# One PSUM bank per phase for the 128-feature output sum, other pairs of matmuls, and the first chunk mixed by VectorE alone

### What does this kernel compute?

```python
w = weight_gen - np.max(weight_gen, axis=-1, keepdims=True)
w = np.exp(w); w = w / (np.sum(w, axis=-1, keepdims=True) + 1e-09)
x_pad = np.concatenate([np.zeros((B, K - 1, D)), x], axis=1)
x_unf = x_pad[:, idx, :].reshape(B, S, K, H, group)
x = np.einsum('bshk,bskhg->bshg', w, x_unf).reshape(B * S, D)
h = x @ moe_w_in;  x = np.maximum(0.01 * h, h) @ moe_w_out
h = x @ moe2_w_in; x = np.where(h > 0, h, np.exp(np.minimum(h, 0)) - 1) @ moe2_w_out
```

### What does the change do?

1. `y_a` has one bank per phase, taken in turn, into which low and high rows both add; `y_b` has two banks in turn as well. So matmuls of low and high rows on `y_a` no longer stand side by side: the last two high-row ones of a step are paired with low-row matmuls of the up product, the first two low-row ones with its high-row matmuls. Only the last three steps keep the two banks apart. TensorE waits on a semaphore of its own between the high-row and the low-row part.
2. The second MLP's input is made right from the PSUM bank; only MLP 2's output is copied (`ya`). Copies, additions, input making and softmax steps are placed at other steps of a phase.
3. Chunk 0 is mixed by VectorE alone, newest tap first, beginning before the padding rows are there; GpSimd does most of the softmax of chunk 1.
4. In two early steps (`ASIDE`) leaky ReLU writes to `act` rather than back to PSUM. The first 64-feature input is first rounded, and its second copy made from that.

```diff
-        ya = [sb(f"ya{m}", [P, T], f32) for m in (0, 1)]
+        ya = sb("ya", [P, T], f32)
-        y_a = [ps(f"y_a_rows{h}", [P, T]) for h in (0, 1)]
-        y_b = ps("y_b", [P, T])
-        turn = ps("turn", [P, T])
+        y_a = [ps(f"y_a{n}", [P, T]) for n in (0, 1)]
+        y_b = [ps(f"y_b{n}", [P, T]) for n in (0, 1)]
+        turn = y_b[1]
...
                 pe.wait_ge(s_open, g)
+                if down is not None:
+                    dm, step, d = down
+                    low(0)
+                    down_a(dm, step, d, HIGH, 1, 1)
+                    low(1)
+                    down_a(dm, step, d, HIGH, 1, 2).then_inc(s_yahigh, 1)
+                    low(2)
+                    high(0)
+                    low(3)
+                    high(1)
+
+                    pe.wait_ge(s_yahigh, d + 1)
+                    down_a(dm, step, d, LOW, 0, 0)
+                    high(2)
+                    down_a(dm, step, d, LOW, 0, 1)
+                    high(3).then_inc(s_up, 1)
+                    return
...
-                bank = y_a[0] if rows == LOW else y_a[1]
-                return nc.tensor.matmul(bank[:, :], dn[m][rows, f, first:first + P], v[rows, s % HB, HALF[i]],
-                                        start=(f == 0 and n == 0), stop=(f == FT - 1 and n == 2))
+                w, v = ((0, hid_hi), (2 * P, hid_hi), (0, hid_lo))[n]
+                bank, start, stop = d // ST % 2, f == 0 and n == 0 and rows == HIGH, f == FT - 1 and n == 2
+                if d < APART:
+                    stop = stop and rows == LOW
+                elif rows == LOW:
+
+                    bank, start = 1 - bank, d == APART and i == 0 and n == 0
...
+            def down_middle(m, s, d):
+
+                down_a(m, s, d, HIGH, 1, 1)
+                down_a(m, s, d, HIGH, 1, 2).then_inc(s_yahigh, 1)
+
+                pe.wait_ge(s_yahigh, d + 1)
+                down_a(m, s, d, LOW, 0, 0)
+                down_a(m, s, d, LOW, 0, 1)
...
-                down_a(m, s, LOW, 0, 1)
-                down_a(m, s, HIGH, 1, 2)
-
-                down_a(m, s, LOW, 0, 2)
+                down_a(m, s, d, LOW, 0, 2)
                 pe.wait_ge(s_yblow, d + 1)
...
-                    if s == LAG - 1 and dm is not None:
-                        take_y(dm, dc, ph - 1)
                     activation(m, c, g, s)
...
+                    if s == LAG and dm is not None:
+                        take_y(dm, dc, ph - 1)
...
-                    if m == 1 and s in (5, 6) and not (known(c) and c >= CH - 2):
-                        mlp1_input_hi(c + 2, s - 5)
-                    if m == 0 and s in (3, 4) and not (known(c) and c == 0):
-                        mlp2_input_hi(c - 1, s - 3)
+                    if m == 1 and s in (4, 5) and c < CH - 2:
+                        mlp1_input_hi(c + 2, s - 4)
+                    if ph == 1 and s in (3, 4):
+                        mlp2_input_hi(0, s - 3)
+                    if m == 0 and c > 1 and s in (1, 2):
+                        mlp2_input_hi(c - 1, s - 1)
...
                 dve.wait_ge(s_x0, 16)
+                dve.wait_ge(s_soft0, SOFT_STEPS)
+                product(6, prod, 0, J)
+                product(5, prod2, 1, J)
+                product(4, mix, 2, J)
+                product(3, staged_rows, 3, J)
+
                 dve.wait_ge(s_x, x_arrived(0))
-                dve.wait_ge(s_soft, SOFT_STEPS)
-                first_mixing(dve, nc.vector, 0, J - J_POOL, s_termv)
+                product(5, prod2, 0, 1)
+                product(4, mix, 0, 2)
+                product(3, staged_rows, 0, 3)
+
+                dve.wait_ge(s_termv, 7)
+                add(mix, staged_rows)
+                product(2, term4, 0, J)
+                product(1, term5, 0, J)
+
+                dve.wait_ge(s_termv, 8)
+                product(0, staged_rows, 0, J)
+
+                dve.wait_ge(s_termv, 10)
+                add(term4, term5)
+
+                dve.wait_ge(s_termv, 12)
+                add(term4, staged_rows)
```

More of the change, by code:

```diff
@@ L206, in attention_leaky_elu_mlps @@
         LAST = 2 * CH - 1
+        PHASES = [(0, 0), (0, 1), (1, 0)]
+        for n in range(2, CH):
+            PHASES += [(0, n), (1, n - 1)]
+        PHASES += [(1, CH - 1)]
         def input_of(m, c):
@@ L559, in up, with low, high @@
                     return
-                pe.wait_ge(s_open, g)
+                def low(n):
+                    if n < 3:
+                        return up_a(LOW, 1, n)
+                    return up_b(LOW, 1, stop=True)
+                def high(n):
+                    if n < 3:
+                        return up_a(HIGH, 0, n)
+                    return up_b(HIGH, 0, stop=True)
+                pe.wait_ge(s_open, g)
+                if down is not None:
[14 more added lines that the diff above has]
+                    return
                 for n in range(3):
[L563 to L566, removed]
+                    low(n)
+                    high(n)
+                half1, half0 = low(3), high(3)
                 if halved(g):
@@ L600, in up_first, with down_b @@
                 high.then_inc(s_up, 1)
-            def down_b(m, s, rows, i, n):
+            def down_b(m, s, d, rows, i, n):
                 f = 2 * s + i
@@ L606, in down_b, with down_a @@
                 start, stop = f == 0 and n == 0 and rows == LOW, f == FT - 1 and n == 1 and rows == HIGH
-                return nc.tensor.matmul(y_b[:, :], dn[m][rows, f, P:2 * P], v[rows, s % HB, HALF[i]], start=start, stop=stop)
-            def down_a(m, s, rows, i, n):
+                return nc.tensor.matmul(y_b[d // ST % 2][:, :], dn[m][rows, f, P:2 * P], v[rows, s % HB, HALF[i]], start=start, stop=stop)
+            def down_a(m, s, d, rows, i, n):
                 f = 2 * s + i
-                first, v = ((0, hid_hi), (2 * P, hid_hi), (0, hid_lo))[n]
-                bank = y_a[0] if rows == LOW else y_a[1]
-                return nc.tensor.matmul(bank[:, :], dn[m][rows, f, first:first + P], v[rows, s % HB, HALF[i]],
-                                        start=(f == 0 and n == 0), stop=(f == FT - 1 and n == 2))
@@ new lines, in down_a, with down_open @@
+                bank, start, stop = d // ST % 2, f == 0 and n == 0 and rows == HIGH, f == FT - 1 and n == 2
[3 more added lines that the diff above has]
+                    bank, start = 1 - bank, d == APART and i == 0 and n == 0
+                return nc.tensor.matmul(y_a[bank][:, :], dn[m][rows, f, w:w + P], v[rows, s % HB, HALF[i]], start=start, stop=stop)
+            def down_open(m, s, d):
+                if s == 0 and d // ST >= 2:
+                    of, c = PHASES[d // ST - 2]
+                    pe.wait_ge(s_yb, d // ST - 1)
+                    if of == 0:
+                        pe.wait_ge(s_min, 2 * c + 1)
+                    else:
+                        pe.wait_ge(s_ya, c + 1)
+                if d:
+                    pe.wait_ge(s_dn, d)
+                down_b(m, s, d, LOW, 0, 0)
+                down_a(m, s, d, HIGH, 0, 0)
+                down_b(m, s, d, LOW, 0, 1)
+                down_a(m, s, d, HIGH, 0, 1)
+                down_b(m, s, d, LOW, 1, 0)
+                down_a(m, s, d, HIGH, 0, 2)
+                down_b(m, s, d, LOW, 1, 1).then_inc(s_yblow, 1)
+                down_a(m, s, d, HIGH, 1, 0)
@@ new lines, in down_close, with down_alone @@
+                down_a(m, s, d, LOW, 1, 0)
+                down_b(m, s, d, HIGH, 0, 1)
+                down_a(m, s, d, LOW, 1, 1)
+                down_b(m, s, d, HIGH, 1, 0)
+                down_a(m, s, d, LOW, 1, 2)
+                down_b(m, s, d, HIGH, 1, 1).then_inc(s_dn, 1)
+            def down_alone(m, s, d):
+                pe.wait_ge(s_lo, d + 1)
+                down_open(m, s, d)
+                if d < APART:
+                    down_middle(m, s, d)
+                else:
+                    down_middle_apart(m, s, d)
+                down_close(m, s, d)
@@ new lines, in down_last @@
+                down_a(1, s, d, HIGH, 1, 0)
+                down_b(1, s, d, LOW, 1, 1).then_inc(s_yblow, 1)
+                down_a(1, s, d, HIGH, 1, 1)
+                down_a(1, s, d, LOW, 0, 1)
+                down_a(1, s, d, HIGH, 1, 2).then_inc(s_yalast, 1)
+                down_a(1, s, d, LOW, 0, 2)
+                pe.wait_ge(s_yblow, END + 1)
+                down_b(1, s, d, HIGH, 0, 0)
+                down_a(1, s, d, LOW, 1, 0)
+                down_b(1, s, d, HIGH, 0, 1)
+                down_a(1, s, d, LOW, 1, 1)
@@ L766, in phase @@
                         continue
+                    d = g - 2 if ph == 1 and s == 1 else g - LAG
                     if ph == 1 and s == 1:
[L769 to L773, removed]
+                        step = ST - 1
                     if known(ph) and ph in (0, 2) and s in (3, 5, 7):
@@ L779, in phase @@
                         pe.wait_ge(*down_split(1, DN_PARTS - 1))
-                    pe.wait_ge(s_lo, g - LAG + 1)
```

(69 more changed lines are left out.)

249 lines of the change are left out of this document (116 added, 133 removed).

### What did one profiled run look like?

How to read it: one execution, slowest core, us unless ns; L and a number is a source line. 1 busy time by engine, 2 the same in 40 slices (tenths; PEclk the granted TensorE clock), 3 DMA queues, 4 the chain that set the end, 5 groups by cost and what they waited for, 6 DMA issues and landing times.

```text
span 1154.9 us, 22749 instructions
## 1 busy us (share of the span) xinstructions
PE 1133.8 (98%) x9804; PEld 920.9 (80%) x9804; DVE 673.9 (58%) x690; ACT 750.0 (65%) x846; POOL 422.4 (37%) x409
## 2 busy tenths in 40 slices
PE   7999999999999999999999999999999999999998
PEld 4878887888878888887888878888887888888886
DVE  7766647456474655647456474564646556464554
ACT  4667758566575765757667575665657667575764
POOL 5745723608044080632707135090541806200000
PEclk9999999999999999999999999999999999999999
DMA  6313021120112102021020111101121020010000
GB/s 176 123 45 94 15 66 29 34 75 29 53 29 80 29 28 67 16 79 28 28 80 28 54 29 53 56 28 53 28 80 29 28 68 27 28 28 28 15 28 28
DMA packets 44723, 55.45 MB, mean 48 GB/s; under 512 B 4116, under 2 KB 32914, under 8 KB 44624
## 3 DMA queue, kind: packets, MB, share of 16 engines
q1 hardware_dynamic: 44624, 54.01, 15.3%
HBM read 36.29 MB, written 17.69 MB: 47 GB/s over the span
## 4 chain that ended last, share of the span: by engine, by line
PE 89%; DVE 4%; ACT 4%; issue 1%; POOL 1%; DMA 0%; SPq 0%; POOLq 0%; ACTq 0%
PE y_a_rows L614 28%; PE hidden L546 28%; PE y_b L607 19%; PE hidden L550 9%; PE hidden L575 5%; DVE hid_lo L1132 2%; DVE act L1107 2%; ACT hid_hi L920 1%; ACT act L904 1%; DMA xw<-in_x_dram 0%; ACT ya L878 0%; DVE up_b_lo L1020 0%; POOL prod L338 0%; POOL act L341 0%; POOL staged L338 0%
## 5 line engine op out<-in xcount | busy, mean ns | idle before, releaser
L614 PE MATMUL y_a_rows<-hid_hi,dn 64*128 64x512 f32 x2048 | 564.3, 386 | 0.0
L607 PE MATMUL y_b<-hid_hi,dn 64*128 64x512 f32 x1024 | 395.9, 387 | 0.5 <-PE y_b L607 0.2
L607 PE MATMUL y_b<-hid_lo,dn 64*128 64x512 f32 x1024 | 395.4, 386 | 0.0
L614 PEld LDWEIGHTS y_a_rows<-hid_hi,dn 64*128 64x128 f32 x2048 | 330.6, 184 | 39.7
L614 PE MATMUL y_a_rows<-hid_lo,dn 64*128 64x512 f32 x1024 | 353.5, 386 | 0.0
L1132 DVE TENSOR_TENSOR hid_lo<-hidden,hid_hi 128x1024 fp32r<-128x1024 f32 x128 | 156.5, 1223 | 206.6 <-ACT hid_hi L920 206.5
L1132 DVE TENSOR_TENSOR hid_lo<-act,hid_hi 128x1024 fp32r<-128x1024 f32 x127 | 172.1, 1355 | 169.7 <-ACT hid_hi L920 169.4
L902 ACT ACTIVATE hidden<-hidden 128x1024 f32<-128x1024 f32 x127 | 128.2, 1009 | 173.0 <-PE hidden L550 173.0
L314 POOL TENSOR_TENSOR mix<-xw,wk 128x384 f32<-128x384 f32 x30 | 38.8, 1294 | 549.3 <-DVE wk L1048 543.9
L904 ACT ACTIVATE act<-hidden 128x1024 f32<-128x1024 f32 x127 | 130.4, 1026 | 132.2 <-PE hidden L550 124.5
L546 PE MATMUL hidden<-in_a_hi,up_a_hi 64*128 64x512 f32 x1020 | 202.8, 394 | 8.8 <-DVE act L1107 5.6
(11 more groups left out here) (108 smaller groups left out, 1195.4 us busy)
## 6 DMA issues: line engine op xcount, KB each, us to landing
xw<-in_x_dram SPq DMA_DIRECT2D x14, 960.0 KB
raw_b<-squares_out SPq DMA_DIRECT2D x60, 96.0 KB, 2.2
out_dram<-staged SPq DMA_DIRECT2D x15, 384.0 KB, 2.6
squares_in<-prod SPq DMA_DIRECT2D x56, 96.0 KB, 2.0
squares_out<-ya SPq DMA_DIRECT2D x15, 256.0 KB, 2.1
raw_a<-squares_in SPq DMA_DIRECT2D x14, 256.0 KB, 2.7
raw_d<-in_moe_w_out_dram SPq DMA_DIRECT2D x8, 384.0 KB, 3.4
raw_a<-in_moe_w_in_dram SPq DMA_DIRECT2D x8, 256.0 KB, 3.6
```

The source lines that it names most:

```text
L607: return nc.tensor.matmul(y_b[:, :], dn[m][rows, f, P:2 * P], v[rows, s % HB, HALF[i]], start=start, stop=stop)
L614: return nc.tensor.matmul(bank[:, :], dn[m][rows, f, first:first + P], v[rows, s % HB, HALF[i]], start=(f == 0 and n == 0), stop=(f == FT ...
```

### How fast was the old version?

| | |
|---|---|
| median of 3 runs | 1156.99 us (1156.66 to 1156.99) |
| profiled execution, its own time | 1156.67 us |
| its span | 1154.9 us |
| TensorE matmul busy | 1133.8 us, 98% |
| VectorE, ScalarE, GpSimd busy | 673.9, 750.0, 422.4 us |
| waits of TensorE for VectorE's `act` (L1107) | 5.6 us in 16 waits |
| wait of TensorE for the first chunk's last sum (GpSimd L341) | 1.2 us, after 2.3 us for its products (L338) |
| granted TensorE clock, mean | 0.996 |

### What was predicted before the run?

The prediction took the first chunk's mixing to bound the first 18 us and TensorE to be the limit from about 30 us. Its sum was 1157 - 4 (head) - 10 (steady part) + 1.3 (unpaired matmuls) = about 1144 us, range 1138 to 1151.

### Did it help?

The edit saved 0.81% of the run time.

The changed kernel takes 1147.37 us (median of 4 runs, 1147.14 to 1147.92) against 1156.99: ratio 0.9919, 95% interval 0.9904 to 0.9933, so 9.6 us less. The forecast was 1144 (1138 to 1151).

What follows compares the result with a forecast made beforehand.

Steps and rivals of the forecast that it cites:

- the term for the head: First 18 us: the first chunk's mixing ends 3 us sooner, a shorter 64-feature input chain gives 1 us more; -4 us.
- the term for the steady part: From about 30 us, TensorE the limit: three quarters of 0.91 us lost around phase changes, over 14.5 rounds, go; -10 us.
- the shorter input chain: In the head: taking the 64-feature input in a shorter chain should give 1 us more.
- weights and TensorE move along: In the head: weights and TensorE behind the earlier mixing move along with it, within the -4 us.
- The first half: In the head: VectorE mixes the first chunk alone from 5.55 us, ending near 14.8, 3 us sooner.
- The two early steps whose matmuls have nothing to pair with: End of phase 0: matmuls can't be paired with the up product; two slots more and a drain each, +1.3 us.
- The rival: TensorE's wait three slots after its high-row matmul drains 0.1 us in 245 steps: +25 us, about 1168; chance of slower 0.06.

### Why was the forecast right, and where its terms were not?

The forecast of 1144 us in a range of 1138 to 1151 held 1147.37, in part by luck: the term for the head was 9 us too good, and the term for the steady part 4 us too small. The gain of 9.6 us comes from the steady part: a round of two phases went from 69.87 to 68.91 us, which is 16 steps of 4.307 us without any loss, and from step 16 to the last step that made 14.4 us. The head (the mixing of the first chunk and the first steps), which was to give 4 us, cost 5.3 us by step 4.

*The steady part: 0.91 us lost in each round of two phases, by copies out of PSUM ahead of the activation and by an input made late, of which three quarters would go, 10 us.* All went, 0.96 us a round and 14.4 us in all. The mechanism was right for the smaller loss and incomplete for the larger. The input of the next MLP 1 phase made one step too late cost 0.27 us a round: with its making moved alone, the kernel before lost just that and took 1152.76 instead of 1156.8 us. The larger loss, 0.64 us, was put down to the copies out of PSUM ahead of the activation. In the trace of the kernel before they held the activation back by 0.25 us (it began at 453.63, the up product had ended at 453.38); the rest, by the same trace, was TensorE's order, the closing part of the down product, five pairs, ahead of the up product in step 2. No run separates the two in the changed kernel. In a kernel with one set of sum banks neither can be moved by itself. With the copies moved behind the activation alone it took 1199.05 us, since the next down product then waited 1.4 us for the banks 30 times; with the up product first alone it took 1181.62 us, since the copies came later, held the activation longer, and TensorE waited 0.4 us for the banks 30 times. The second set of banks is what allows both at once. With the banks kept and the copies put ahead of the activation again, the kernel took 1165.31 instead of 1141.15 us (both with the repair of the head told below). What the omitted copy of MLP 1's output gave by itself was not tried.

*The head: mixing 3 us sooner, 1 us from the shorter input chain, weights and TensorE move along, 4 us.* The first half held: the mix ended at 14.96 us instead of 17.75 on VectorE (GpSimd's share ended near 18.2), step 2 stood 5.0 us ahead, and this mixing alone put into the kernel before gave 3.2 us. The step that failed is that the weights move along. GpSimd does the softmax of the second chunk first and only then signals that the buffers of the first are free, 6.5 us after they are. The next x load and, behind it in the same queue, the third quarter of the up weights were issued at 21.47 and 23.14 us (before: 18.29 and 19.54); ScalarE rounds these weights ahead of the next activation, and TensorE waited 8.5 us in one piece. After that the granted clock was 0.50, the level of 1.2 GHz, for 5.7 us, about 2.7 us more. With the signal put ahead of the softmax alone the kernel took 1141.15 us instead of 1147.37.

Even then the head gave little: VectorE's splitting of the weights and ScalarE's rounding of them fill the first phase. With the signal put ahead of the softmax TensorE still waited 2.5 us and went at the lower clock afterwards, and when one more step wrote to `act` instead of PSUM, so that it need not wait there, it waited 3.3 us one step later, 1142.03 us in all. So the earlier mix is seen in full only as far as those two engines follow. Of the 3.9 us that step 2 was ahead of the kernel before in that trace, 0.6 were left at step 4; in another trace with the same program up to there it was 1.9 of 5.1.

*The two early steps whose matmuls have nothing to pair with: 1.3 us.* Steps 7 to 8 took 12.10 us instead of 10.46, 1.6 us more: right. Not priced was that phase 1 runs 1.3 us shorter between steps 8 and 11; that step 9 writes to `act` makes about 0.4 us of that by the traces, and what makes the rest was not tried alone.

*The rival: TensorE's wait for its own high-row matmul drains it, 25 us.* It cost nothing at a distance of three slots (a slot is the 0.227 us of a pair), 0.68 us: every step takes 4.31 us. With the wait put one slot behind that matmul a step took 4.69 us, and the kernel 1235.46 us. The Trainium skill ("TensorEngine Tiling (Array Packing)", section Gotcha 1: PSUM Pressure) states that different row tiles can't access one PSUM bank at the same time; that is the constraint which makes these matmuls clash, and no run here puts two on one bank to show it.

The sum by parts, after minus before: head to step 2 -5.0, steps 2 to 4 +10.3, steps 7 to 8 +1.6, steps 8 to 11 -1.3, steps 16 to 255 -14.4, end -0.4: -9.2 us of span.

### What carries over to other kernels?

A signal that frees buffers belongs at once behind the work that frees them, on an in-order engine ahead of anything else given to it: work moved to a "free" engine delayed a DMA queue and everything issued behind it, 6.2 us here. Where a wait ends last by a fraction of a microsecond in every round, ask what orders the engines on both sides of it: each of two single moves made this kernel 25 and 42 us slower, and a second set of banks made both possible together. TensorE's wait on its own result was free here with 0.68 us of independent work between and cost 0.38 us with 0.23, so measure that distance rather than avoid the wait.

### What did the runs show of the hardware?

- TensorE's granted clock fell after single long waits. In the kernel before it stayed at 1.00 after waits of 1.2 and 0.6 us, but was 0.50 from 10 to 13 us, after a wait of 2.3 us. With the signal ahead of the softmax it was 0.51 from 16 to 18 us, after a wait of 2.2 us, and 0.74 on the mean of 30 to 36 us, after one of 2.5 us. In the changed kernel it was 0.50 for 5.7 us once TensorE went on after 8.5 us, with pairs 0.425 us apart instead of 0.227.
- Matmuls on the two halves of the array's rows do not keep the program's pairs. With two high-row matmuls in a row and then two low-row ones in each step, the high rows ran two slots ahead of the low rows all through, and a step lost 0.40 us by its wait and no slot. The Trainium skill ("TensorE: Matmul & The Clock Gate", section The mechanism) says that matmuls start in program order; the starts recorded in that run differ.
- VectorE's subtraction for the down weights (128x256 and 128x512) took 0.42 and 0.69 us while GpSimd was idle, and 1.09 and 1.35 us beside GpSimd's mixing. VectorE's subtraction for the low part of a step, 128x1024, took up to 1.83 us with both inputs in SBUF and never more than 1.23 us with one of them in PSUM. The Trainium skill ("SBUF — State Buffer", section Who interferes with whom) gives the rule, that a VectorE instruction with two inputs in SBUF contends with a GpSimd instruction that reads SBUF. By that rule, the trace agrees.
- Loads landed at different times in traces of the same program: ScalarE, waiting for the third quarter of the up weights, could begin to round it at 22.74 us in one and at 25.90 us in another, and step 4 began at 34.48 and 38.11 us there. That is as much as most of the head's terms, so a term of the head read from one trace's step starts, as in the table and the sum above, is uncertain by a few microseconds.
